# The first 20 turns of a chunked attention, written out call by call in another order on each engine

## The edit

On each engine the prologue is partly reordered and the turns 0 to 19 of the loop become a list of calls in an order of its own; the loop begins at turn 20. The functions that are called are the same, and each list holds the calls that the loop made up to there. The diff is cut to the part up to about turn 4; the lists go on in the same manner to turn 19.

```diff
+    TURN_0 = 20
...
@@ gpsimd
-            for u in range(UNITS):
+            pool.wait_ge(c_prod, 2)
+            decay(3)
+            pool.wait_ge(c_prod, 4)
+            decay(4)
+            decay(5)
+            move_state(0)
+            move_state(1)
+            pool.wait_ge(c_prod, 5)
...
+            for u in range(TURN_0, UNITS):
@@ vector
             square_re(0)
+            mag2(0)
             lowest_re(0)
-            mag2(0)
+            highest_im(0)
             ratio(0)
-            highest_im(0)
             ln_a(0)
+            highest_im(1)
             square_re(1)
             lowest_re(1)
             mag2(1)
-            highest_im(1)
             fraction(0)
             ratio(1)
+            fraction(1)
             lowest_re(2)
-            fraction(1)
+            ln_a(1)
+            ratio(2)
+            rotate(0)
             square_re(2)
-            ratio(2)
-            ln_a(1)
-            rotate(0)
+            fraction(2)
             rotate(1)
-            fraction(2)
-            for u in range(UNITS + 3):
+            mag2(2)
+            highest_im(2)
+            fraction(3)
+            mask(0)
+            lowest_re(3)
+            mask(1)
+            add_carry(1)
+            rotate(2)
+            add_kv(0)
+            ln_a(2)
+            sum_logits(0)
+            mask(2)
+            rotate(3)
+            mask(3)
+            fraction(4)
+            mag2(3)
+            add_kv(1)
...
@@ scalar
-            ln_exp_tables()
             square_im(0)
             ln_re(0)
+            ln_exp_tables()
+            ln_mag2(0)
             inverse_re(0)
-            ln_mag2(0)
             inverse_mag(0)
             correction(0)
             trig_tables()
             angle(0)
-            square_im(1)
             ln_exp_tables()
             ln_re(1)
+            square_im(1)
+            decays(0)
             inverse_re(1)
-            decays(0)
             ln_mag2(1)
-            ln_re(2)
-            decays(1)
-            inverse_re(2)
             inverse_mag(1)
             correction(1)
+            decays(1)
+            ln_re(2)
+            inverse_re(2)
+            trig_tables()
             act_e.wait_ge(s_pc, POOL_REC)
-            trig_tables()
             trig(0, 0)
             angle(1)
             angle(2)
-            square_im(2)
             ln_exp_tables()
             decays(2)
-            for u in range(UNITS + 3):
+            evacuate(0)
+            square_im(2)
+            decays(3)
+            evacuate(1)
+            ln_mag2(2)
+            inverse_mag(2)
+            trig_tables()
+            evacuate(2)
+            trig(0, 1)
+            ln_exp_tables()
+            evacuate(3)
+            correction(2)
+            take_yT(0)
...
@@ tensor
-            for u in range(UNITS + 3):
+            transpose(0)
+            kv(0)
+            cumulate(3, 0)
+            transpose(1)
+            scores(0)
+            transpose(2)
+            scores(1)
+            y_transposed(0)
+            transpose(3)
+            kv(1)
+            scores(2)
+            y_transposed(1)
+            scores(3)
+            transpose(4)
+            rows_and_logits(0, 4)
...
+            for u in range(TURN_0, UNITS + 3):
```

More of the change, by code:

```diff
@@ L345, in build @@
         PIECES = [(0, slice(0, B // 2)), (0, slice(B // 2, B))] + [(m, slice(0, B)) for m in range(1, NCH)]
-        EARLY = 3
         CUMULATE = {0: 3}
@@ L535, in _ @@
             decay(2)
-            for u in range(UNITS):
+            pool.wait_ge(c_prod, 2)
[6 more added lines that the diff above has]
+            pool.wait_ge(c_prod, 5)
+            decay(6)
+            decay(7)
+            decay(8)
+            pool.wait_ge(c_prod, 7)
+            decay(9)
+            decay(10)
+            move_state(2)
+            move_state(3)
+            move_state(4)
+            pool.wait_ge(c_prod, 8)
+            decay(11)
+            decay(12)
+            move_state(5)
+            move_state(6)
+            pool.wait_ge(c_prod, 11)
+            decay(13)
+            decay(14)
+            move_state(7)
+            for u in range(TURN_0, UNITS):
                 m, at = divmod(u, 2 * B)
@@ L1092, in _ @@
             mag2(1)
-            highest_im(1)
             fraction(0)
             ratio(1)
+            fraction(1)
             lowest_re(2)
-            fraction(1)
+            ln_a(1)
+            ratio(2)
+            rotate(0)
             square_re(2)
-            ratio(2)
-            ln_a(1)
-            rotate(0)
+            fraction(2)
             rotate(1)
-            fraction(2)
-            for u in range(UNITS + 3):
+            mag2(2)
[15 more added lines that the diff above has]
+            add_kv(1)
+            fraction(5)
+            sum_logits(1)
+            mask(4)
+            ratio(3)
+            fraction(6)
+            ln_a(3)
+            mask(5)
+            fraction(7)
+            mask(6)
+            add_kv(2)
+            rotate(4)
+            sum_logits(2)
+            mask(7)
+            add_carry(2)
+            rotate(5)
+            lowest_re(4)
+            fraction(8)
+            add_kv(3)
+            highest_im(3)
+            sum_logits(3)
+            mask(8)
+            rotate(6)
+            mag2(4)
+            fraction(9)
+            mask(9)
+            highest_im(4)
+            fraction(10)
+            add_kv(4)
+            mask(10)
+            sum_logits(4)
+            mask(11)
+            rotate(7)
+            fraction(11)
+            ratio(4)
+            add_kv(5)
+            mask(12)
+            ln_a(4)
+            mask(13)
+            rotate(8)
+            add_carry(3)
+            add_kv(6)
+            sum_logits(5)
+            mask(14)
+            rotate(9)
+            sum_logits(6)
+            mask(15)
+            mask(16)
+            add_kv(7)
+            fraction(12)
+            sum_logits(7)
+            lowest_re(5)
+            mask(17)
+            fraction(13)
+            rotate(10)
+            mag2(5)
+            fraction(14)
+            mask(18)
+            highest_im(5)
+            for u in range(TURN_0, UNITS + 3):
                 m, at = divmod(u, 2 * B)
@@ L1109, in _ @@
                     add_kv(done)
-                if u % 2 and 3 <= u != 2 * B - 1 and (u + 1) // 2 < NT:
+                if u % 2 and (u + 1) // 2 < NT:
                     rotate((u + 1) // 2)
-                if u == 0:
-                    mag2(2)
                 if prepared and at == 2:
@@ L1117, in _ @@
                     ln_a(prepared)
-                if 1 <= u <= UNITS:
+                if u <= UNITS:
                     mask(u - 1)
@@ L1121, in _ @@
                     sum_logits(done)
[L1122 to L1133, removed]
                 if prepared and at == 0:
@@ L1143, in _ @@
                     fraction(CUMULATE[u])
[L1144 to L1148, removed]
                 if u == UNITS - 9:
@@ L1395, in _, with exps @@
                                 a_im[b, :, 0:P, :].rearrange("h s d -> s h d")).then_inc(c_aa[0][0], 16)
-            ln_exp_tables()
+            def exps(t0, t1, shifted, ready, count):
+                act_e.wait_ge(shifted, count)
+                nc.scalar.activation(rt[:, 2, t0:t1].rearrange("p t e -> p (t e)"),
+                                     rt[:, 1, t0:t1].rearrange("p t e -> p (t e)"), ACT.Exp).then_inc(ready, 1)
             square_im(0)
             ln_re(0)
+            ln_exp_tables()
+            ln_mag2(0)
             inverse_re(0)
-            ln_mag2(0)
             inverse_mag(0)
@@ new lines, in _ @@
+            evacuate(1)
[8 more added lines that the diff above has]
+            take_yT(0)
+            ln_re(3)
+            evacuate(4)
+            rows(0)
+            square_re(3)
+            square_im(3)
+            decays(4)
+            inverse_re(3)
+            evacuate(5)
+            decays(5)
+            take_yT(1)
@@ new lines, in _ @@
+            ln_mag2(3)
+            rows(1)
+            inverse_mag(3)
+            evacuate(6)
+            correction(3)
+            decays(6)
+            evacuate(7)
+            ln_re(4)
+            decays(7)
+            trig_tables()
+            take_yT(2)
+            trig(1, 0)
+            rows(2)
+            angle(3)
+            trig(1, 1)
+            evacuate(8)
+            ln_exp_tables()
+            square_re(4)
+            evacuate(9)
+            decays(8)
+            take_yT(3)
@@ new lines, in _ @@
+            rows(3)
+            evacuate(10)
+            square_im(4)
+            inverse_re(4)
+            decays(9)
+            evacuate(11)
+            ln_mag2(4)
+            decays(10)
+            take_yT(4)
+            rows(4)
+            inverse_mag(4)
+            correction(4)
+            evacuate(12)
+            decays(11)
+            evacuate(13)
+            trig_tables()
+            take_yT(5)
+            angle(4)
+            absolute(2, 0)
```

(121 more changed lines are left out.)

## The program it belongs to

```python
# q, k, v, a_re, a_im: (4, 8, 768, 48)
for t in range(S):                       # a decaying, rotating state per head
    new_re = ar * S_re - ai * S_im       # ar, ai: a of step t, its magnitude capped
    new_im = ar * S_im + ai * S_re
    S_re, S_im = new_re + kv, new_im     # kv = outer(k[t], v[t])
    y[:, :, t] = einsum('bhd,bhde->bhe', q[:, :, t], S_re)
...
x = moe(y)        # 3072 tokens x 384, top 1 of 8 experts, 384 -> 1024 -> 384
out = (silu(x @ w_gate) * (x @ w_val)) @ w_out     # 384 -> 1536 -> 384
```

## Where the time went without the edit

| what | before |
|---|---|
| median of three runs | 1004.0 us |
| profiled execution | 1003.42 us |
| its span | 1001.7 us |
| TensorE busy, share of the span | 928.1 us, 93% |
| VectorE busy | 560.8 us, 56% |
| ScalarE busy | 374.7 us, 37% |
| GpSimd busy | 179.2 us, 18% |
| TensorE clock granted, mean | 0.971 |
| first matmul of a transpose (L1643) | 33.25 us |
| the trig table load of turn 13 (L1303) | 113.70 us |
| the same of turn 21, one chunk on | 154.71 us |

### One profiled run, no edit

One profiled execution on the slowest core, in us unless ns is written; L12 is line 12 of the kernel. 1 busy time (PEld: TensorE's weight loads), 2 busy tenths in 40 slices (PEclk: granted clock), 3 DMA queues, 4 the chain that ended last, 5 costly groups with the idle time before them and its releaser, 6 DMA issues.

```text
span 1001.7 us, 15490 instructions
## 1 busy us (share of the span) xinstructions
PE 928.1 (93%) x5986; PEld 885.2 (88%) x5986; DVE 560.8 (56%) x960; ACT 374.7 (37%) x536; POOL 179.2 (18%) x207
## 2 busy tenths in 40 slices
PE   1597999999958999999999999999999999999996
PEld 0476888788947999999999999999999999999995
DVE  6978767765464666666643444445444444545442
ACT  7977888856443444444441110010111011110101
POOL 6233333433743221010000010010101000010101
PEclk9787999999968999999999999999999999999999
DMA  9996761630258977776421010000001010000000
GB/s 173 155 162 102 100 120 19 94 60 1 97 176 271 297 250 230 252 223 206 137 97 51 1 48 1 25 24 24 24 2 48 1 32 17 25 24 1 24 2 24
DMA packets 201782, 90.57 MB, mean 90 GB/s; under 512 B 150479, under 2 KB 196831, under 8 KB 201700
## 3 DMA queue, kind: packets, MB, share of 16 engines
q1 hardware_dynamic: 188772, 62.92, 28.2%
q0 software_dynamic: 4288, 14.18, 4.0%
q10 hardware_dynamic: 8640, 12.39, 3.7%
HBM read 69.72 MB, written 19.72 MB: 89 GB/s over the span
## 4 chain that ended last, share of the span: by engine, by line
PE 84%; ACT 4%; issue 4%; DVE 3%; DMA 3%; SPq 2%; POOL 1%; POOLq 0%; ACTq 0%; DVEq 0%
PE psum L1846 29%; PE psum L1858 15%; PE psum L1797 10%; PE psum L1810 10%; PE psum L1643 4%; PE psum L1652 4%; PE psum L1633 2%; PE psum L1688 2%; PE psum L1669 2%; PE psum L1622 2%; PE psum L1691 1%; SPq L628 1%; PE psum L1624 1%; ACT L1303 1%; PE psum L1767 1%
## 5 line engine op out<-in xcount | busy, mean ns | idle before, releaser
L1846 PE MATMUL psum<-xT_parts,w_parts 128*128 128x384 f32 x1728 | 318.5, 337 | 1.5 <-DVE xT_parts L1276 1.5
L1846 PEld LDWEIGHTS psum<-xT_parts,w_parts 128*128 128x128 f32 x1728 | 303.9, 188 | 1.8 <-issue 1.8
L1285 DVE TENSOR_TENSOR group_work<-group_work,psum 128x384 f32<-128x384 f32 x96 | 53.3, 555 | 234.8 <-ACT group_work L1600 231.0
L1600 ACT ACTIVATE group_work<-psum 128x384 f32<-128x384 f32 x96 | 47.2, 492 | 364.1 <-PE psum L1846 359.6
L1858 PE MATMUL psum<-w_parts,act_parts 128*128 128x384 f32 x864 | 168.0, 338 | 1.6 <-DVE act_parts L1292 1.6
L1858 PEld LDWEIGHTS psum<-w_parts,act_parts 128*128 128x128 f32 x864 | 152.4, 188 | 4.3 <-DVE act_parts L1292 4.3
L1797 PE MATMUL psum<-xT_parts,expert_parts 128*128 128x400 f32 x576 | 120.0, 354 | 0.0
L612 POOL DMA_INDIRECT out<-group_work,sorted_id x24 | 23.5, 979 | 535.3 <-ACT group_work L1607 530.4
L1810 PE MATMUL psum<-act_parts,expert_parts 128*128 128x400 f32 x576 | 114.9, 343 | 0.0
L1797 PEld LDWEIGHTS psum<-xT_parts,expert_parts 128*128 128x128 f32 x576 | 106.6, 193 | 0.2
L1810 PEld LDWEIGHTS psum<-act_parts,expert_parts 128*128 128x128 f32 x576 | 104.9, 188 | 0.2
(11 more groups left out here) (199 smaller groups left out, 1049.8 us busy)
## 6 DMA issues: line engine op xcount, KB each, us to landing
group_work<-in_w SPq DMA_DIRECT2D x128, 192.0 KB
yT_scratch<-group_work ACTq DMA_DIRECT2D x8, 600.0 KB, 5.7
arena<-in_q SPq DMA_DIRECT2D x24, 192.0 KB, 4.0
arena<-in_k SPq DMA_DIRECT2D x24, 192.0 KB, 4.2
arena<-in_v SPq DMA_DIRECT2D x24, 192.0 KB, 4.3
x_scratch<-x_all SPq DMA_DIRECT2D x24, 192.0 KB, 1.9
group_work<-yT_scratch SPq DMA_DIRECT2D x8, 576.0 KB, 3.8
xs_scratch<-group_work POOLq DMA_DIRECT2D x7, 576.0 KB, 5.5
```

The source lines that it names most:

```text
L1285: link(nc.vector.tensor_tensor(sig[:, w % 2, :], sig[:, w % 2, :], psum[:, w % 2, 0:GW], ALU.mult))
L1846: last = nc.tensor.matmul(psum[:, b, 0:GW], wt[:, i, k, f * P:(f + 1) * P], x_p[:, j, g % 2, k, 0:GW], start=(k == n == 0), stop=(k == KC ...
```

## On the chip

The edit saved 0.89% of the run time.

The kernel takes 992.82 us (median of four, 991.64 to 994.66), against 1002.14 us of the kernel before beside it: a ratio of 0.9911, 95% interval 0.989 to 0.9932, so 9.3 us faster. The profiled execution took 994.66 us, its span is 992.9 us. In the two traces the chip does the same work: TensorE was busy 924.4 us (928.1 before), ScalarE 375.7 (374.7), VectorE 559.9 (560.8).

What follows compares the result with a forecast made beforehand. TensorE bounds the kernel but also waits in the first 20 turns. Gains of 2, 1, 3, 3 and 2 us sum to 11, less about 2.5 for new waits: 8.5, so 1004.0 - 8.5 = 995.5 us, range 986 to 1003.

Steps and rivals of the forecast that it cites:

- The wait for ln_a(1) shrinks: First turns: inverse_mag(1) and its correction now precede ln_re(2); rotate(0), delayed by a square, is the real gate, counted 2 us.
- Every engine keeps its calls and their work: All engines, up to turn 20: only the order of calls changes, so everything behind should only move in time.
- rotate(2) 1 us more: Early turns: a reduction and the 1.49 us correction leave its path, evacuate(2) and lowest_re(3) enter it; 1 us gained.
- rotate(3) 3 us beyond these: Early turns: rotate(3), begun at 59.14 us behind fraction(4), now comes before it; 3 us, part given back later.
- Less waiting for take_yT and a better clock up to 90 us: TensorE up to 90 us: shorter waits for take_yT and a granted clock above 0.52 give about 3 us.
- Turns 8 to 20, 2 us: Turns 8 to 20: the packed orders of calls give another 2 us.
- Less 2.5 us for new waits: First 20 turns: new waits made by the new order take back about 2.5 us of the gain.
- that stall: Late rotate(1) or mask(0) stops its engine; TensorE idle and at lower clock 5 us more: 1009 us; slower, chance 0.11.

## Review

### Why the prediction was right, and which of its terms were not

The prediction was 995.5 us in a range of 986 to 1003, 8.5 us less than the 1004.0 then measured. The kernel takes 992.82 us, 9.3 us less than the 1002.14 us beside it (ratio 0.9911, 0.989 to 0.9932). Way and size were right.

The main cause: on ScalarE, and likewise on VectorE, the long operations that prepare the next chunk were moved into the time in which the engine had waited for TensorE, so that the short ones that TensorE waits for come sooner. Between 30 and 150 us ScalarE had waited 21.4 us for TensorE and now waits 9.5; for VectorE, 23.7 us became 7.7. Experiments bear this out for one stretch of ScalarE, worth 3.08 of the 9.93 us by which the trig table load of turn 21 comes earlier in the trace. No run gave one engine alone its new order, so what VectorE's order and TensorE's own are worth is read from the traces and not shown. That stretch is around turn 8. Before, ScalarE idled 5.59 us in front of evacuate(8), and only then did two sines and a logarithm (0.84, 0.94 and 1.47 us) ahead of take_yT(3), for which TensorE waits; evacuate(8) to take_yT(3) took 8.45 us. With the sines in the idle time and the logarithm earlier still it takes 5.37. With the new order for the calls from turn 8 on alone, the logarithm still in its way, it took 6.75 us and the kernel 998.96 us (ratio 0.9966, interval 0.9939 to 0.9993), with 4.96 us of the 9.93 us that the whole change leads by there. That the sequence of calls, and not the clock, is behind these 8.45 us is shown by filling TensorE's 4.0 us wait ahead of turn 8 with 14 unused matmuls: from 70 to 90 us the clock was 1.00, and the 8.45 us did not change. In the traces before and after ScalarE is busy without a gap in this stretch, so its own operations alone set its length.

How the 9.93 us divide between early and late calls: with the new order up to turn 7 alone 1.46 us were left at turn 21, and the kernel took 1001.72 us. That and the 4.96 us of the new order from turn 8 on add up to 6.42 us. Most of the missing 3.5 us are, as I read the traces, calls that cross the cut between them. take_yT(2) goes ahead of the sines of trig(1,0) only in the whole change: 74.06 us against 75.38, 1.3 us; in the early half alone the second of these sines waited 1.33 us for a transfer. The logarithm of piece 4 gets out of the way only in the whole change: 1.4 us. The last 0.8 us is what the early half lost on its way to take_yT(3), 17.20 us from take_yT(2) against 16.37 before.

Term by term (the prediction added the first three up, so 6 us up to rotate(3)):

- The wait for ln_a(1) shrinks, and the gate behind it, rotate(0), comes 2 us earlier, since a square leaves its path: wrong, 0.95 us later. TensorE's wait did shrink, from 9.6 to 7.8 us, but it ended at 31.45 us instead of 30.52. The step that failed is "Every engine keeps its calls and their work": it took ScalarE's prologue as merely reordered, while the call that loads the table went behind two operations that need one, and those brought their own loads: three loads of 1.28 us up to 11.3 us instead of one, and two of them in the open. With the load put back to the head the first rotate came at 28.59 us, 1.8 us earlier than before, near the 2 us counted, and the table load of turn 21 came 3.87 us earlier than in the kernel after. The whole kernel then took 991.03 us against 992.82, a difference within the intervals. The Trainium skill, ScalarE: Activation LUTs, section Step-by-step: what each stage is for, says that the compiler places a load right before the activation whose set isn't active; the trace agrees (7.84 us, right in front of the logarithm at 9.13). Its section What ACT_TABLE_LOAD costs also gives about 1380 ns of drain beside the load of 1283 ns; no such time is in this trace, where the operation before ends at 7.82 us, the load takes 1.28 and the next begins at 9.13.
- rotate(2) 1 us more: wrong in sum, for it came 0.41 us later than before (48.71 us) where 3 us earlier were expected by then. Against rotate(0) it gained 0.54 us of the 1. It still stands behind mask(1), a reduction and add_carry. The late start of the prologue is in this too: with the load at the head it came at 46.60 us.
- rotate(3) 3 us beyond these: more than counted, 4.27 us beyond rotate(2), so 3.86 us earlier in all (55.28 against 59.14 us) where the three terms made 6. Before, VectorE did mask(3) and fraction(4) first and waited 1.68 and 1.71 us for TensorE in front of them; now rotate(3) goes ahead of both.
- Less waiting for take_yT and a better clock up to 90 us, 3 us: right in size, 3.52 us between take_yT(2) and take_yT(3), but 3.08 of it from ScalarE's order. The prediction had read the clock of 0.52 as time to be had. Filling the wait with 14 unused matmuls showed what the clock is worth by itself in the old order: 2.06 us at evacuate(8) and take_yT(3), 0.65 us at turn 21, since TensorE then waited 2.29 us for ScalarE and fell to half speed there. With the new order up to turn 7 the same matmuls gave 3.10 us at take_yT(3) and 1.50 us at turn 21. So the time was there to be had, but part of it, and in the old order most of it, was lost again at the next wait.
- Turns 8 to 20, 2 us: right, 2.79 us from take_yT(3) to take_yT(8), and just as much with the late order alone (49.49 us against 52.29). Which of the reordered calls bring it, no run shows.
- Less 2.5 us for new waits: one is there as named, for mask behind the second rotation and a reduction, 3.9 us of TensorE in two waits. The prediction had priced that stall, if it went on, as 5 us slower than before. The first mask did come 4.25 us later (44.19 against 39.94 us), and evacuate(2), which now has inverse_mag(2) and a table load ahead of it, 5.24 us later. But the next gate was rotate(3), and there, at 55.28 us, the kernel was ahead: the late calls had slack and the stall did not go on.

So the sum was right partly by compensation, which is luck: the first two terms, 3 us together, came out as 0.41 us later at rotate(2), while the third and the two behind it, 8 us together, came out at 10.58 (4.27, 3.52 and 2.79), and of the 2.5 us for new waits only 0.25 us are seen between rotate(3) and take_yT(2), where the lead is 3.61 us.

### What to carry to other kernels

Where engines take turns on one chain, look for the engine that waits just ahead of a long operation which nobody needs yet, and move that operation into the wait; read it from the waits of the engines that are not the bottleneck, since their idle time is where the work can go. When calls are reordered on ScalarE, move the table load with the first operation that needs it, and count the loads afterwards: in one of the runs a logarithm between operations of the other table cost three loads, and a lead of 4.96 us at turn 21 became 1.80. A low clock behind a wait is first of all a sign of the wait: raising it with filler work gained 2.06 us for the next calls here and 0.65 us in the end, because the engine that TensorE waits for kept its own pace and the next wait brought the low clock back.

### What the runs showed of the hardware

- TensorE after idling: behind 4.0 us of idle time (74.3 to 78.3 us) eight transposes took 1.97 us instead of 1.09, and this lasted to about 90 us although TensorE was busy nearly throughout. With the new order from turn 8 on, the same 4.0 us of idle time were followed by scores of 1.96 us, but the transposes at 84.02 us took 1.09 us again. Behind 2.29 us the score matmuls took 1.95 us instead of 1.08 in the kernel with 14 unused matmuls, yet behind 2.30 us in that with 30 they took 1.08: the length of the idle time alone does not decide. Behind 0.95 us (93.7 to 94.7) nothing of the kind was seen. The Trainium skill, TensorE: Matmul & The Clock Gate, section What's actually happening, gives two states, 1.2 and 2.4 GHz, idle and busy; the two durations, 1.8 to 1, agree nearly.
- A lead won early is either lost at the next wait or carried on to the hundredth: from turn 20 to the end of the attention the two traces run 9.92 to 9.94 us apart, and the old sequence of calls between take_yT(3) and take_yT(8) took 52.29 us in three kernels and the new one 49.49 or 49.50 in four, with quite different beginnings. In the two kernels with 14 unused matmuls, where TensorE fell to half speed behind take_yT(3), the old one took 1.4 to 1.6 us more (53.71 and 53.89).
- 14 unused matmuls of 128x128 in fp32 took 3.39 us, 30 took 6.96 us: 232 to 242 ns each in the profile, which lists two records for each.
